# Feature table split as the mixing ends, weight chunks split inside the second transform, three fold buffers, and the rounding constant taken off on ScalarE

## The chip, the cores and the metric

The kernel is one program on one core of a Trainium2 chip. The metric is the device time of one execution in microseconds (us). Before the change three runs took 607.08, 607.72 and 609.77 us; their median is 607.72 us.

## The reference

Inputs are q, k, v of shape (2, 8, 768, 64), a few weight matrices, a number of sink tokens (4) and a window (128). With B = 2, S = 768, D = 512:

```python
# attention: scores of the last 128 keys and 4 sinks, softmax, times v -> x (B, S, D)
theta = x @ w_theta
zr, zi = x * cos(theta), x * sin(theta)
u = x + w_tok_r @ zr + w_tok_i @ zi              # mixing over tokens
x2 = u + maximum(u @ w_ch, 0)                    # channel product
u2 = x2 + real(fft(fft(x2, axis=1), axis=2))     # over tokens and features
un = (u2 - mean(u2)) / sqrt(var(u2) + 1e-6)
out = u2 + maximum(un @ w_ch1, 0) @ w_ch2        # feed-forward, hidden width 2048
```

## The kernel before, in words

Every large product runs in a 4-byte float format that TensorE reads rounded. To keep precision each operand is split in a rounded high part and a remainder (`_hi`, `_lo`), and each product is three matmuls: high by high, high by low, low by high. The helper `three` issues them, and every matmul of these products is recorded at line 1135. For data, ScalarE mostly writes the high part (a copy that rounds) and VectorE or GpSimd the remainder (a subtraction).

The work runs in stages, and each of the five engines has its own instruction list, written out in order; semaphores connect them. SP issues the loads.

- Attention, in 24 "duos" of two query tiles (to about 90 us of the trace).
- Mixing, 12 steps t (two batches of six token tiles). TensorE computes theta of a later tile (`angles`), turns x to tokens by features (`turn_x`), and multiplies z of tile t into banks 0 to 5 (`mix`). ScalarE adds a large constant to theta / 2 pi, so that the number of whole turns is rounded (`whole_turns`); VectorE takes the constant off again and reduces theta (`reduce`, lines 954 to 968), and after the sines VectorE and GpSimd make z. Before step 0, `begin_sums` waits for VectorE's reading of the theta banks, and `mix` for `z_lo`. At the end, ScalarE and VectorE split the sums in the banks into x_hi and x_lo (lines 760 and 1017).
- Channel product (`channel_mix`), four groups of four tiles, 12 matmuls a tile, in banks 6 and 7 in turn: a tile starts when VectorE's `ch_tile` two tiles before is done, which adds GpSimd's `sum_x`.
- First transform over tokens by parity: GpSimd folds each row block of x2 (`fold`: a sum and a difference), ScalarE rounds (`round_fold`), VectorE makes the remainder (`rest_fold`); the fold lies in one of two buffers `fold_f`, which is free again after `rest_fold`. `features(b)` multiplies the folds with the feature table `cd_hi`, `cd_lo`, in seven parts. The table arrives as half of itself (chunk `dft_d`); the other half is its mirror image, which ScalarE writes (`mirror_table`, `mirror_rest`), and GpSimd writes zeros in two columns.
- Second transform, six token tiles (`tokens(t)`): turns of x2, a cosine product with the table `cs`, a sine product. ScalarE copies both (`copy_parts`), GpSimd builds the mixed rows (`mixed_rows`, lines 638 to 642), VectorE adds them to the turned x2 (`sum_rows`, `u2`) and makes the mean. ScalarE sums the squares (`square_rows`, line 819).
- Normalised rows `un_f` (VectorE, line 1065) are turned by TensorE (`turn_un`, line 1314), and split again (ScalarE line 832, VectorE line 1073).
- Feed-forward, three chunks of 512 tokens. For each of 16 hidden tiles f, `up(c, f)` has 12 matmuls and `down(c, f - 2)` has 12. ScalarE writes `h_hi` (line 885), VectorE `h_lo` (line 1116). In the first chunk the weights are split as well: ScalarE casts chunk f + AHEAD (`split_hi`, line 312), GpSimd makes the remainders (`split_mlp`, line 326), SP then loads a new chunk into the slot of the stage. In the last four steps of a chunk the next chunk's rows are turned; `un_lo` of the second chunk lies where the weight stage is, and waits for the last split.

`ORDER` (line 371) sets the order of work on all engines from the channel product on: ch 0, ch 1, ch 2, features 0, ch 3, tokens 0, tokens 1, features 1, tokens 2 to 5. Buffers are placed by hand in the core's memory; areas are used again when their first content is dead, so a table can be written earlier only where its place is free earlier.

The loads of the tables and weights go through two stage slots: chunk c is loaded when chunk c - 2 has been split (line 439).

## Time and profile before

| | |
|---|---|
| median of three runs | 607.72 us (607.08 to 609.77) |
| the profiled execution | 610.25 us, span 608.3 us |
| TensorE busy | 578.8 us, 95% of the span |
| VectorE, ScalarE, GpSimd busy | 272.0, 208.6, 234.3 us |
| mean granted clock of TensorE | 0.976 |
| chain that ended last | 76% TensorE, 10% VectorE, 6% GpSimd, 5% issue |

The profile is one execution. PE is TensorE's matmuls, DVE is VectorE, ACT ScalarE, POOL GpSimd, SP the engine that issues loads. In a row, the tile written stands before the arrow and what is read behind it. A number in square brackets is the time that the engine stood idle before the instruction, and what ended it. Matmuls overlap, so the length of a piece of TensorE's work is best read from one start to the next. A granted clock of 1.00 is 2.4 GHz and one of 0.50 is 1.2 GHz.

### The profile page before, as it was taken

Reading aid. Unit: us, or ns where it says so; the run is one execution under the profiler, and the core shown is the slowest. Engines: PE = TensorE matmul, PEld = TensorE weight load, DVE = VectorE, ACT = ScalarE, POOL = GpSimd, SP = SyncE. Lnnn points to the kernel's source line nnn. Section 1 sums busy time; section 2 is a strip of 40 time slices with the busy share of each in tenths; the row PEclk is TensorE's granted clock in tenths of the full one; section 3 lists DMA queues with packets and bytes.
Section 4 is the critical chain, followed back from the end, with each engine's and each line's share of the span. In section 5 each row is a group of like instructions: output and inputs, shape, how many; then the busy total and the mean of one; then the engine's idle time right before and its main releaser. Section 6 shows DMA issues by size and latency. Waiting matters only on the chain.

```text
span 608.3 us, 8921 instructions
## 1 busy us (share of the span) xinstructions
PE 578.8 (95%) x3503; PEld 483.6 (79%) x3503; DVE 272.0 (45%) x564; ACT 208.6 (34%) x509; POOL 234.3 (39%) x253
## 2 busy tenths in 40 slices
PE   7989998999999999799988999969999999999997
PEld 4767777888888888699976888858888888888885
DVE  6999979867485536454543111212211123201112
ACT  5898954343143214223545333311111111101110
POOL 7899986443242325655346544430100000200000
PEclk8999998999999999989997999979999999999999
DMA  8999011300000020310002333300100000100001
GB/s 202 255 203 264 3 53 53 103 36 36 0 2 1 1 87 6 133 36 1 1 2 70 103 105 103 103 1 1 69 1 0 1 1 1 70 1 0 1 1 70
DMA packets 10058, 33.12 MB, mean 54 GB/s; under 512 B 1424, under 2 KB 2064, under 8 KB 10000
## 3 DMA queue, kind: packets, MB, share of 16 engines
q1 hardware_dynamic: 9216, 30.58, 17.8%
q0 software_dynamic: 480, 1.57, 0.7%
q8 instruction: 28, 0.46, 0.3%
q10 hardware_dynamic: 320, 0.39, 0.2%
q14 instruction: 14, 0.11, 0.1%
HBM read 29.39 MB, written 3.15 MB: 53 GB/s over the span
## 4 chain that ended last, share of the span: by engine, by line
PE 76%; DVE 10%; POOL 6%; issue 5%; ACT 2%; DMA 1%; ACTq 0%; DVEq 0%; POOLq 0%
PE banks L1135 74%; DVE e_sb L913 3%; DVE pt_own L941 2%; DVE pt_prev L942 1%; POOL x_lo L556 1%; POOL w_lo L326 1%; PE banks L1314 1%; POOL mixed L638 1%; DMA q_in<-qT 1%; POOL x_f L568 1%; DMA stage<-dft_s 1%; PE banks L1223 1%; POOL x L617 1%; POOL mixed L640 1%; ACT x_hi L760 0%
## 5 line engine op out<-in xcount | busy, mean ns | idle before, releaser
L1116 DVE SCALAR_TENSOR_TENSOR h_lo<-banks,h_hi 128x512 fp32r<-128x512 f32 x48 | 33.2, 691 | 202.1 <-ACT h_hi L885 202.1
L885 ACT ACTIVATE h_hi<-banks 128x512 fp32r<-128x512 f32 x48 | 28.7, 598 | 214.1 <-PE banks L1135 214.1
L1135 PE MATMUL banks<-un_hi,w_hi 128*128 128x512 f32 x192 | 76.5, 398 | 2.9 <-POOL w_lo L326 2.9
L1135 PE MATMUL banks<-w_hi,h_hi 128*128 128x512 f32 x192 | 76.4, 398 | 0.0
L1135 PE MATMUL banks<-un_lo,w_hi 128*128 128x512 f32 x192 | 76.2, 397 | 0.0
L1135 PE MATMUL banks<-un_hi,w_lo 128*128 128x512 f32 x192 | 75.8, 395 | 0.0
L1135 PE MATMUL banks<-w_lo,h_hi 128*128 128x512 f32 x192 | 75.4, 393 | 0.0
L1135 PE MATMUL banks<-w_hi,h_lo 128*128 128x512 f32 x192 | 75.3, 392 | 0.0
L326 POOL TENSOR_TENSOR w_lo<-stage_mlp,w_hi 128x512 fp32r<-128x512 f32 x32 | 40.7, 1293 | 39.2 <-ACT w_hi L312 39.2
L1135 PE MATMUL banks<-tok_hi,z_hi 128*128 128x512 f32 x192 | 51.0, 347 | 0.8 <-DVE z_lo L1002 0.8
L1135 PE MATMUL banks<-tok_lo,z_hi 128*128 128x512 f32 x192 | 50.7, 345 | 0.0
L1135 PE MATMUL banks<-tok_hi,z_lo 128*128 128x512 f32 x192 | 49.7, 340 | 0.0
L673 POOL DMA_INDIRECT out<-u,token_of x6 | 6.0, 999 | 111.4 <-DVE u L1128 110.5
L690 ACT ACTIVATE e_sb<-e_sb,negmax 128x260 f32<-128x260 f32 (+1 forms) x96 | 46.4, 486 | 4.8 <-DVE negmax L913 4.1
L1135 PEld LDWEIGHTS banks<-un_hi,w_hi 128*128 128x128 f32 x192 | 36.7, 191 | 11.2 <-POOL w_lo L326 3.3
L1135 PEld LDWEIGHTS banks<-un_hi,w_lo 128*128 128x128 f32 x192 | 36.8, 191 | 8.2
L1135 PEld LDWEIGHTS banks<-un_lo,w_hi 128*128 128x128 f32 x192 | 36.8, 191 | 7.8
L1135 PEld LDWEIGHTS banks<-w_hi,h_lo 128*128 128x128 f32 x192 | 36.3, 189 | 8.0
L1135 PEld LDWEIGHTS banks<-w_hi,h_hi 128*128 128x128 f32 x192 | 36.5, 190 | 7.5
L1135 PEld LDWEIGHTS banks<-w_lo,h_hi 128*128 128x128 f32 x192 | 36.5, 190 | 7.5
L1135 PE MATMUL banks<-k_in,q_in 64*128 64x260 f32 (+1 forms) x192 | 32.7, 424 | 5.2 <-DVE negmax L913 2.1
L913 DVE CUSTOM_DVE_ANT_0 e_sb<-banks,mask 128x260 f32<-128x260 f32 (+1 forms) x96 | 34.8, 400 | 4.8 <-PE banks L1135 4.7
(165 smaller groups left out, 1196.1 us busy)
## 6 DMA issues: line engine op xcount, KB each, us to landing
stage_mlp<-w SPq DMA_DIRECT2D x16, 512.0 KB, 3.3
v_sb<-v SPq DMA_DIRECT2D x8, 576.0 KB, 22.1
stage<-w_tok SPq DMA_DIRECT2D x6, 768.0 KB, 4.3
k_in<-kT SPq DMA_DIRECT2D x14, 198.0 KB, 15.3
q_in<-qT SPq DMA_DIRECT2D x14, 192.0 KB, 16.5
stage<-dft_s SPq DMA_DIRECT2D x3, 768.0 KB, 5.7
out<-u SPq DMA_DIRECT2D x5, 256.0 KB, 2.1
stage<-w_theta SPq DMA_DIRECT2D x2, 512.0 KB, 11.1
```

The lines of the kernel that those rows point to most:

```text
L326: last = nc.gpsimd.tensor_tensor(lo, src, hi.bitcast(F32), ALU.subtract)
L556: nc.gpsimd.tensor_tensor(duo_x(x_lo, d), x_t[:, d % 2], duo_x(x_hi, d).bitcast(F32), ALU.subtract).then_inc(xlo_done, 1)
L568: nc.gpsimd.tensor_tensor(xf_slot(t)[:], x_hi[b][:, :, cols].bitcast(F32), x_lo[b][:, :, cols].bitcast(F32), ALU.add).then_inc(xf_made, 1)
L617: nc.gpsimd.tensor_tensor(y, x_hi[b][:, m, cols].bitcast(F32), x_lo[b][:, m, cols].bitcast(F32), ALU.add).then_inc(x_summed, 1)
L638: nc.gpsimd.tensor_tensor(mx[:, 0:HALF_D].rearrange("p (i e) -> p i e", e=2), by_freq(c_part), by_freq(s_part), ALU.subtract)
L640: nc.gpsimd.tensor_tensor(mx[:, D:HALF_D:-1].rearrange("p (i e) -> p i e", e=2), by_freq(c_part), by_freq(s_part), ALU.add).then_inc(mixed ...
L690: last = nc.scalar.activation(e, e, ACT.Exp, bias=negmax[:, 2 * u + a:2 * u + a + 1], scale=-1.0, accum_out=rowsum[:, 2 * u + a, 0:1])
L885: nc.scalar.activation(h_hi[:, g % 3], bank[UP_BANK[g % 3]][:], ACT.Relu).then_inc(hhi_done, 1)
L913: last = nc.vector.tensor_tensor_reduce(out=e_sb[:, u % ER, a, 0:W], in0=bank[2 * (u % 2) + a][:, 0:W], in1=mask[:, min(j, 2), 0:W], scale ...
L941: nc.vector.tensor_tensor(pt_own[:, d % PTR, :, 0:n], rows, own_mask[:, kind, :, 0:n], ALU.mult)
L1116: nc.vector.scalar_tensor_tensor(out=h_lo[:, g % 3], in0=bank[UP_BANK[g % 3]][:], scalar=0.0, in1=h_hi[:, g % 3].bitcast(F32), op0=ALU.max ...
L1135: return pe.matmul(o, lhsT, rhs, start=start, stop=stop, skip_group_check=True)
```

## The change

Four things change. (1) ScalarE casts, mirrors and completes the feature table at the last mixing step, ahead of the splitting of the sums, and VectorE makes its remainder there; to allow this the tables are placed elsewhere, and the sums and folds on GpSimd are in another order. (2) The fold buffers are three instead of two, and `features` waits for the folds one by one in its first part. (3) The first two weight chunks of the feed-forward are split during the second features and tokens, a third one after tokens 3, and later ones three ahead; `square_rows` of tiles 2 to 5 move into the first four steps of the feed-forward and write their unused result to bank 7; `rest_un` and `normalise` stand ahead of `sum_rows`. (4) ScalarE subtracts the rounding constant in a second instruction.

```diff
--- before.py
+++ after.py
@@ -129,6 +129,8 @@
                 return A1 + f * WT
+            if f in (4, 7):
+                return B0 + 49152 + f // 7 * WT
             return A + (f - 2) * WT if f < 14 else A1 + (f - 12) * WT
@@ -175,6 +177,8 @@
         def w2_place(f):
+            if f < 2:
+                return A + (2 + 3 * f) * WT
             if f < 4:
@@ -194,16 +198,17 @@
-        fold_f = at("fold_f", C0 + 45056, [P, 2, 2, HALF_S])
...
+        FOLDS = 3
+        fold_f = at("fold_f", C0 + 46464, [P, FOLDS, 2, HALF_S])
@@ -371,7 +376,7 @@
         PARTS = 2 * NH + 1
-        AHEAD = 2
+        EARLY, AHEAD = 2, 3
         UP_BANK = (6, 4, 5)
@@ -621,10 +626,10 @@
                 pool.wait_ge(x2_done, b * 2 * ND + ND + m + 1)
-                if k >= 2:
-                    pool.wait_ge(foldlo_done, k - 1)
+                if k >= FOLDS:
+                    pool.wait_ge(foldlo_done, k - FOLDS + 1)
                 left, right = x2[:, b, m, S - 2:HALF_S - 1:-1], x2[:, b, m, HALF_S - 1:0:-1]
-                to = fold_f[:, k % 2]
+                to = fold_f[:, k % FOLDS]
                 nc.gpsimd.tensor_tensor(to[:, 0, 1:HALF_S], left, right, ALU.add)
@@ -642,23 +647,24 @@
-            for i in range(2 * ND):
+            for i in range(3 * ND):
                 sum_x(i)
+            for k in range(ND):
+                fold(k)
             pool.wait_ge(cd_made, 1)
...
             nc.gpsimd.memset(cd_hi[:, :, 1, 0:1].bitcast(F32), 0.0).then_inc(cd_made, 1)
-            for m in range(ND):
-                sum_x(2 * ND + m)
-            for k in range(ND):
-                fold(k)
             for m in range(ND):
...
                 mixed_rows(t)
-                if t >= B * NH - AHEAD:
-                    split_mlp(pool, t - B * NH + AHEAD)
+                if t == 1:
+                    for f in range(EARLY):
+                        split_mlp(pool, f)
+                if t == NH:
+                    split_mlp(pool, EARLY)
             pool.wait_ge(s_mm, B * NH)
@@ -702,6 +708,8 @@
                                      scale=INV_2PI).then_inc(turns_sem, 1)
+                act.wait_ge(turns_sem, 2 * t + 1)
+                nc.scalar.activation(turns[:, t % 2], turns[:, t % 2], ACT.Copy, bias=-MAGIC).then_inc(turns_sem, 1)
@@ -732,6 +740,20 @@
+            def mirror_table():
+                src = stage[first["dft_d"] % 2][:, 0:4 * HALF_D].rearrange("p (e k c i) -> p e k c i", e=2, k=2, c=2)
+                nc.scalar.copy(cd_hi[:, 2:4, :, 0:P], src[:, 0])
+                nc.scalar.mul(cd_hi[:, 2:4, :, P:HALF_D], src[:, 1], -1.0)
+                nc.scalar.copy(cd_hi[:, 2:4, 0, HALF_D:FREQ], src[:, 0, :, 1, 0:2])
+
+            def mirror_rest():
+
+                act.wait_ge(w_lo, first["dft_d"] + 1)
+                nc.scalar.copy(cd_lo[:, 2:4, :, 0:P], cd_lo[:, 0:2, :, 0:P].bitcast(F32))
+                nc.scalar.mul(cd_lo[:, 2:4, :, P:HALF_D], cd_lo[:, 0:2, :, P:HALF_D].bitcast(F32), -1.0)
+                nc.scalar.copy(cd_lo[:, 2:4, 0, HALF_D:FREQ],
+                               cd_lo[:, 0:2, 0, HALF_D:FREQ].bitcast(F32)).then_inc(cd_made, 1)
+
             for t in range(B * NS):
@@ -752,6 +774,10 @@
                         split_hi(act, first["ch"] + i)
+                    act.wait_ge(w_in[first["dft_d"] % 2], 16 * (first["dft_d"] // 2 + 1))
+                    mirror_table()
+                    split_hi(act, first["dft_d"])
+                    mirror_rest()
                 if s == 0 and b == 1 or t == B * NS - 1:
@@ -763,29 +789,15 @@
-
             def round_fold(k):
...
                 act.wait_ge(x2_done, b * 2 * ND + ND + m + 1)
-                if k >= 2:
-                    act.wait_ge(foldlo_done, k - 1)
-                nc.scalar.copy(fold_f[:, k % 2, :, 0], x2[:, b, m, ::1 - S]).then_inc(ends_copied, 1)
+                if k >= FOLDS:
+                    act.wait_ge(foldlo_done, k - FOLDS + 1)
+                nc.scalar.copy(fold_f[:, k % FOLDS, :, 0], x2[:, b, m, ::1 - S]).then_inc(ends_copied, 1)
                 act.wait_ge(ends_copied, k + 1)
                 act.wait_ge(fold_done, k + 1)
-                nc.scalar.copy(fold_hi[b][:, :, m], fold_f[:, k % 2]).then_inc(foldhi_done, 1)
+                nc.scalar.copy(fold_hi[b][:, :, m], fold_f[:, k % FOLDS]).then_inc(foldhi_done, 1)
@@ -816,7 +828,7 @@
                     act.wait_ge(stats_done, 2 * t + mirror)
-                    nc.scalar.activation(square[:], u2[:, n], ACT.Square, bias=less_mean[:, n:n + 1],
+                    nc.scalar.activation(square[:] if t < 2 else bank[7][:], u2[:, n], ACT.Square, bias=less_mean[:, n:n + 1],
                                          accum_out=squares[:, n:n + 1]).then_inc(stats_done, 1)
@@ -837,18 +849,13 @@
                         nc.scalar.copy(signs_r[0:1], signs[0:1]).then_inc(signs_made, 1)
-                        act.wait_ge(w_in[first["dft_d"] % 2], 16 * (first["dft_d"] // 2 + 1))
-                        mirror_table()
-                        split_hi(act, first["dft_d"])
                         split_hi(act, first["dft_s"])
...
                         split_hi(act, first["dft_s"] + 1)
-                        mirror_rest()
                         round_fold(0)
-                        round_fold(1)
                     elif n == 2:
-                        round_fold(2)
-                        round_fold(3)
+                        for m in range(1, ND):
+                            round_fold(m)
                         split_hi(act, first["dft_s"] + 2)
@@ -860,20 +867,19 @@
                             deviation(0)
+                        if n and i >= PARTS - EARLY:
+                            split_hi(act, first["mlp"] + i - PARTS + EARLY)
                 else:
...
                         square_rows(0)
-                    if n >= 3:
-                        square_rows(n - 1)
-                    if n >= B * NH - AHEAD:
-                        split_hi(act, first["mlp"] + n - B * NH + AHEAD)
                     for m in UN_AFTER.get(n, ()):
                         round_un(0, m)
-
-            square_rows(B * NH - 1)
+                    if n == NH:
+                        split_hi(act, first["mlp"] + EARLY)
+
             act.wait_ge(s_mm, B * NH)
@@ -885,6 +891,8 @@
                         split_hi(act, first["mlp"] + f + AHEAD)
+                    if c == 0 and f < B * NH - 2:
+                        square_rows(2 + f)
                     if c + 1 < NCH:
@@ -954,17 +962,15 @@
                 k, th = turns[:, t % 2], theta[:, t % 2]
-                dve.wait_ge(turns_sem, t + 1)
+                dve.wait_ge(turns_sem, 2 * t + 2)
                 if t >= 2:
                     dve.wait_ge(sines, t - 1)
-                nc.vector.tensor_scalar(k, k, -MAGIC, None, ALU.add).then_inc(reduce_step, 1)
-                dve.wait_ge(reduce_step, 4 * t + 1)
                 nc.vector.scalar_tensor_tensor(out=th, in0=k, scalar=-TWO_PI_HI, in1=theta_bank(t)[:],
                                                op0=ALU.mult, op1=ALU.add).then_inc(reduce_step, 1)
-                dve.wait_ge(reduce_step, 4 * t + 2)
+                dve.wait_ge(reduce_step, 3 * t + 1)
                 nc.vector.scalar_tensor_tensor(out=th, in0=k, scalar=-TWO_PI_LO, in1=th,
                                                op0=ALU.mult, op1=ALU.add).then_inc(reduce_step, 1)
-                dve.wait_ge(reduce_step, 4 * t + 3)
+                dve.wait_ge(reduce_step, 3 * t + 2)
                 nc.vector.tensor_scalar(th, th, PI_SAFE, -PI_SAFE, ALU.min, ALU.max).then_inc(reduced, 1)
@@ -990,7 +996,7 @@
                                                op1=ALU.mult).then_inc(reduce_step, 1)
-                dve.wait_ge(reduce_step, 4 * (t + 1))
+                dve.wait_ge(reduce_step, 3 * (t + 1))
                 if t >= 2:
@@ -1006,6 +1012,7 @@
                         split_lo(dve, first["ch"] + i)
+                    split_lo(dve, first["dft_d"])
                 if s == 0 and b == 1 or t == B * NS - 1:
@@ -1020,7 +1027,7 @@
                 dve.wait_ge(foldhi_done, k + 1)
-                nc.vector.tensor_tensor(fold_lo[b][:, :, m], fold_f[:, k % 2], fold_hi[b][:, :, m].bitcast(F32),
+                nc.vector.tensor_tensor(fold_lo[b][:, :, m], fold_f[:, k % FOLDS], fold_hi[b][:, :, m].bitcast(F32),
                                         ALU.subtract).then_inc(foldlo_done, 1)
@@ -1080,19 +1087,19 @@
                             ch_tile(n * ND + m)
-                        if n == 0 and m in (1, 3):
-                            split_lo(dve, first["dft_d"] + m // 2)
-                        if n == 1 and m == 0:
+                        if n == 0 and m == 3:
+                            split_lo(dve, first["dft_s"])
+                        if n == 1 and m == 1:
                             split_lo(dve, first["dft_s"] + 1)
-                        if n % 2 and m >= 2:
-                            rest_fold(n // 2 * ND + m - 2)
-                        if n == 2 and m < 2:
-                            rest_fold(m + 2)
+                        if n == 2:
+                            for k in ((0,), (1, 2), (3,), ())[m]:
+                                rest_fold(k)
                         if n == 2 and m == 3:
                             split_lo(dve, first["dft_s"] + 2)
+                        if n == 3 and m:
+                            rest_fold(ND + m - 1)
                     if n == 3:
-                        rest_fold(ND + 2)
-                        rest_fold(ND + 3)
+                        rest_fold(2 * ND - 1)
                 elif kind == "dft_d":
@@ -1100,11 +1107,11 @@
                 else:
-                    sum_rows(n)
                     for m in UN_AFTER.get(n, ()):
...
                             normalise(0, m + 2)
+                    sum_rows(n)
@@ -1208,7 +1215,7 @@
                 else:
-                    pe.wait_ge(reduce_step, 4 * (t - 1) + 2)
+                    pe.wait_ge(reduce_step, 3 * (t - 1) + 1)
                 for kt in range(ND):
@@ -1247,14 +1254,14 @@
                     pe.wait_ge(eye_rounded, 1)
-                    pe.wait_ge(reduce_step, 2)
+                    pe.wait_ge(reduce_step, 1)
                     pe.wait_ge(xtok_copied, 2)
...
                     elif d == 2:
-                        pe.wait_ge(reduce_step, 6)
+                        pe.wait_ge(reduce_step, 4)
                     for hl, x in enumerate((x_hi, x_lo)):
@@ -1336,7 +1343,6 @@
                     pe.wait_ge(ulo_done, U_PARTS * B)
-                pe.wait_ge(foldlo_done, ND * (b + 1))
                 for i in range(PARTS):
@@ -1352,6 +1358,8 @@
                     for kt in range(ND):
+                        if i == 0:
+                            pe.wait_ge(foldlo_done, ND * b + kt + 1)
                         width_ = HALF_D if cs else FREQ
...
```

## Rows read from the trace of the kernel before

**Rows 1.** timeline of PE: start us, length us, engine, line, operation, tiles, [idle before]

```profile
95.80 0.50 PE L1135 MATMUL banks<-x_hi,eye_r 128*128 128x512 f32 x1 [1.15 <-DVE theta L962]
...
97.82 0.75 PE L1135 MATMUL banks<-tok_hi,z_hi 128*128 128x512 f32 x1 [0.82 <-DVE z_lo L1002]
...
242.33 0.44 PE L1135 MATMUL banks<-x_hi,wch_hi 128*128 128x384 f32 x1 [1.04 <-DVE x L951]
...
257.31 0.44 PE L1135 MATMUL banks<-x_hi,wch_hi 128*128 128x384 f32 x1 [4.28 <-DVE x L951]
...
319.16 0.66 PE L1314 MATMUL banks<-eye_f,un_f 128*128 128x128 f32 x4 [2.50 <-DVE un_f L1065]
...
330.66 0.80 PE L1135 MATMUL banks<-un_hi,w_hi 128*128 128x512 f32 x1 [2.88 <-POOL w_lo L326]
...
404.75 1.08 PE L1314 MATMUL banks<-eye_f,un_f 128*128 128x128 f32 x4 [5.16 <-DVE un_lo L1073]
```

**Rows 2.** windows: stretch, length, busy us (instructions) of PE, PEld, DVE, ACT, POOL, clock, DMA

```profile
98.00:108.00 10.00, 10.00 (x49) 8.64 (x50) 9.86 (x9) 4.89 (x7) 6.31 (x4) 0.83 0.24 80
...
412.50:604.00 191.50, 191.50 (x852) 157.54 (x851) 36.53 (x57) 23.30 (x41) 6.00 (x6) 1.00 0.03 12
```

**Rows 3.** timeline of PE, first two channel tiles and the first transform's start

```profile
232.80 0.34 PE L1135 MATMUL banks<-x_hi,wch_hi 128*128 128x384 f32 x1
...
234.88 0.33 PE L1135 MATMUL banks<-x_hi,wch_hi 128*128 128x384 f32 x1
...
265.26 0.28 PE L1135 MATMUL banks<-cd_hi,fold_hi 128*128 128x258 f32 x1
```

**Rows 4.** timeline, DMA issues (last number: us to landing), and duration (min/median/max) by line

```profile
248.11 0.11 POOL L648 MEMSET cd_lo<- 128x4 f32 x1 [6.33 <-ACT cd_lo L777]
...
233.00 1.56 ACT L760 CAST x_hi<-banks 128x512 fp32r<-128x512 f32 x3 [15.36 <-PE banks L1135]
...
stage<-dft_d SPq DMA_DIRECT2D x1, 512.0 KB, 3.7
...
L617 POOL TENSOR_TENSOR x<-x_hi,x_lo x16: 1007/1026/1739, 233.1 to 265.8; 128x384 f32<-128x384 f32 x16
...
L1023 DVE TENSOR_TENSOR fold_lo<-fold_f,fold_hi x8: 947/1436/1790, 255.0 to 290.5; 128x768 fp32r<-128x768 f32 x8
```

**Rows 5.** timeline, the second transform from token tile 3 to its end

```profile
306.97 1.10 POOL L638 TENSOR_TENSOR mixed<-parts_sb 128x256 f32<-128x256 f32 x1 [11.42 <-ACT parts_sb L811]
...
310.54 0.08 DVE L1033 DVE_READ_ACCUMULATOR2_ANT u_sum<- 128x1 f32 x1
...
311.97 0.60 PE L1314 MATMUL banks<-eye_f,un_f 128*128 128x128 f32 x4
312.40 0.60 PE L1373 MATMUL banks<-eye_f,x 128*128 128x128 f32 x4
...
316.07 0.60 PE L1314 MATMUL banks<-eye_f,un_f 128*128 128x128 f32 x4
...
324.87 0.39 PE L1135 MATMUL banks<-un_hi,w_hi 128*128 128x512 f32 x1
```

**Rows 6.** timeline, first down-product of PE and h_hi of ACT late in chunk 0

```profile
339.12 0.39 PE L1135 MATMUL banks<-w_hi,h_hi 128*128 128x512 f32 x1
...
393.72 0.60 ACT L885 ACTIVATE h_hi<-banks 128x512 fp32r<-128x512 f32 x1 [3.82 <-PE banks L1135]
...
399.63 0.60 ACT L885 ACTIVATE h_hi<-banks 128x512 fp32r<-128x512 f32 x1 [3.80 <-PE banks L1135]
...
412.65 0.60 ACT L885 ACTIVATE h_hi<-banks 128x512 fp32r<-128x512 f32 x1 [6.19 <-PE banks L1135]
```

**Rows 7.** by line: the split of weights on ACT (mean ns) and on POOL (min/median/max)

```profile
L312 ACT CAST w_hi<-stage_mlp 128x512 fp32r<-128x512 f32 x32 | 18.1, 615 | 0.0
...
L326 POOL TENSOR_TENSOR w_lo<-stage_mlp,w_hi x32: 1262/1290/1441, 320.6 to 402.5; 128x512 fp32r<-128x512 f32 x32
```

**Rows 8.** by line: VectorE's subtraction of the constant, duration min/median/max

```profile
L960 DVE TENSOR_SCALAR turns<-turns x12: 412/1425/1510, 84.8 to 207.7; 128x512 f32<-128x512 f32 x12
```

29 lines of the change are left out of this document (9 added, 20 removed).

## The prediction

> **What bounds the kernel now.** I read the timeline of TensorE first, for every instruction with idle time ahead of it. After the attention part there are seven such places of note [rows 1]: two as the mixing starts (1.15 us for theta, 0.82 for z_lo), 1.04 and 4.28 in the channel product for x, 2.50 in the second transform for un_f, 2.88 as the feed-forward part starts, for a weight remainder, and 5.16 at the end of its first chunk, for un_lo. Everywhere else TensorE follows itself. Then the windows [rows 2]: in 191.5 us of uninterrupted matmuls its clock is 1.00, but 0.83 in the 10 us after the first two waits. The reader is to see that a wait is paid twice: once as idle time and once as matmuls at 1.2 instead of 2.4 GHz behind it. After the wait of 1.04 I saw no such fall (1.04 is about all that its tile comes late by); the waits of 2.50 us and over cost clearly more than their idle time, as the terms below show. So I price each wait by the distance between two starts of TensorE less the distance of the same work at full speed. Outside these waits the kernel is bound by its matmuls, whose number the change leaves alone.
>
> **The channel product and the feature table.** A tile is 12 matmuls of 384 columns, and two tiles start 2.08 us apart [rows 3]. Twelve tiles from 232.80 would end at 232.80 + 12 x 2.08 = 257.76; the first transform's first matmul is at 265.26. Loss: 7.50 us. What holds tile 9 back is a chain: GpSimd stands 6.33 us for cd_made before it may write two tiny zero columns, since ScalarE has its part of the table's remainder done only then, at 248.1 [rows 4]; GpSimd's third set of sums and its folds are queued behind that, VectorE waits for the first fold in its own order, and the finish of a tile stands behind it.
> The change moves the whole split of the table (five casts and negations of high parts, the remainder, three mirror instructions) to where ScalarE has been idle for 15.36 us before its next instruction at 233.00 [rows 4]. The table's transfer is issued as VectorE frees its slot, after the first channel-weight remainder, which I put 1 us behind the start of that idle time (217.6, so 218.7), and lands 3.7 us later [rows 4], near 222.5. By the durations of casts of its kind (0.62 us for 512 columns [rows 7]), ScalarE has four such and small ones before the remainder, 2.5 us, VectorE the remainder, 2.4 to 3, and ScalarE the mirror, 1.3: ready near 229.5, some 3.5 us before 233.00. The next transfer on SP's queue (the second dft_s chunk, which needs this slot of the stage) is then issued near 228 and no longer in the middle of the product, so the wait of ScalarE for it goes as well. Cost 0; if the table were later than 233, every further us would delay the rounding of the sums.
> What is late next? GpSimd now does 12 sums at 1.03 us from 233 on [rows 4], say to 246, then folds (two instructions of the same width each, so 2.05 by the same row). Folds 0, 1, 2 end near 252; fold 3 needs the first of the three buffers back, which VectorE gives after tile 8 (its matmuls end at 251.5) and one fold remainder, near 253. Fold 3 is written at 255.1, rounded by ScalarE near 256, and VectorE has remainders 1 and 2 and tile 10 to do before remainder 3. A remainder takes 0.95 to 1.79 us, 1.44 in the middle [rows 4]. With 1.44 the fourth is there at 259.3. TensorE, which now waits for each of the four in turn, wants it after nine matmuls of the first part, 257.76 + 1.1 = 258.9. New wait: 0.5 us; bounds 0 (all at 0.95) and 1.7 (all at 1.79). The two zero columns are now written after fold 3, near 255.3, before they are needed. For the second batch nothing is tighter than it was: its folds have the second product and two token tiles in front of them.
> The row shows that the same remainder takes either 0.95 or up to 1.79 us. The Trainium skill (SBUF — State Buffer, "Who interferes with whom") says that an instruction of VectorE with two SBUF inputs cannot run while a GpSimd instruction that reads SBUF holds the port they share. By it the remainders 1 to 3 all wait, as GpSimd goes straight on with sums, and the new wait is nearer to 1.7; with the shortest duration of the row it would be 0.
> Term: 7.50 - 0.5 = 7.0 us.
>
> **The second transform.** Tokens tile 4 starts at 312.40 and ends at 316.07, so a tile takes 3.67; the turn of un_f before it takes 0.43 (311.97 to 312.40) [rows 5]. From 316.07 two turns and tile 5 would take 0.86 + 3.67 = 4.53 and end at 320.60; the feed-forward part starts at 324.87 [rows 5]. Loss: 4.27. The reason is VectorE's order: the third and fourth normalised rows stand behind sum_rows of the tile before, which waits for GpSimd's mixed rows. The change puts remainder and normalise ahead of sum_rows, and takes square_rows of tiles 2 to 5 out of ScalarE's queue here, so un_f is there near 314.5. Next in line is tile 5's own wait for sum_rows of tile 3. The un_f that ended the wait at 319.16 [rows 1] was made behind it, with the mean and a remainder between, some 2 us, so sum_rows 3 ended near 317.1; TensorE would come at 316.93: 0.15 us of wait.
> What is added here is on GpSimd: the first two weight chunks (4 instructions of 1.29, 5.2 us [rows 7]) between mixed rows 1 and 2. ScalarE's halves are placed after parts 5 and 6 of the second features, near 302 to 304.4, so GpSimd is done near 308.1, where mixed rows 2 started at 306.97 after 11.42 us of idle time [rows 5]. From there to the end of sum_rows 2 it was 3.65 us (310.62 [rows 5]), so it now ends at 311.75; tile 4 wants it at 312.40. Slack 0.65: cost 0; with the 11.42 us of GpSimd idle before it, only a late cast of ScalarE could make it more, and I allow 1.1. The third chunk, before mixed rows 4, delays those by 0.8, and they are wanted only by the second up-product, over 2 us later.
> Term: 4.27 - 0.15 = 4.1 us; lower bound 3.
>
> **The start of the feed-forward part.** From 324.87 to the first down-product at 339.12 [rows 6] lie 36 matmuls. A step of 24 takes 5.91 - 0.43 = 5.48 (two h_hi starts at 393.72 and 399.63 [rows 6], with one turn between them), so 36 take 8.22 and the loss is 14.25 - 8.22 = 6.03: the 2.88 of wait and the half clock behind it. The cause: only one chunk and a half are split when the products start, because mixed rows 5 and the squares stand in front. With three chunks ready the first three up-products have their weights, and the fourth chunk is split 5 us before it is wanted. The eight squares moved here (a pair taken as three casts of 512 columns [rows 7], 1.8 us of ScalarE) make h_hi 1 and 2 late by up to 2.4 us, but h_lo 1 is first wanted by up-product 3, 3 us later. Its new target is bank 7, which nothing uses in these steps. Term: 6.0; lower bound 5.
>
> **The end of the first chunk.** h_hi steps are 5.91 apart and then once 399.63 to 412.65 = 13.02 [rows 6]: loss 7.11. un_lo of the next chunk lies on the weight stage, so its first remainder waits for the last split. With splits three ahead instead of two, the last one is issued one step (5.91) sooner, and the same 4.9 us after its h_hi un_lo is there near 398.7; TensorE wants it at 399.6. The wait of 5.16 goes and 0.9 is left in hand. Each stage slot is also loaded a step sooner, so the transfers keep their distance. Term: 7.1; lower bound 6.
>
> **The turns.** In steady mixing TensorE waits for nothing, and GpSimd, VectorE and ScalarE have time over; moving twelve instructions there from VectorE (0.41 us alone, 1.43 in the middle, 1.51 at most [rows 8]) to ScalarE (about 0.6, as other casts of 512 columns [rows 7]) is worth 0. It counts only as mixing starts: there VectorE's instruction, at its longest of 1.51 us since GpSimd is busy beside it, stands before both waits. The first (1.15) goes. For the second, z_lo, the following VectorE instructions now meet GpSimd's, and I give back 1.0 (the row's two lengths), so it comes 0.5 sooner. TensorE then has one gap of 0.82 + 1.15 - 0.5 = 1.5 in place of two [rows 1]. Between a gap of 1.04 that brought no slow clock and one of 2.50 that did, 1.5 is nearer to the first, so I take the 1.7 us that the clock of 0.83 over 10 us cost as gained too [rows 2]. Term: 2.2; bounds 0 and 3.7 (all idle time and the whole clock loss).
>
> **Sum.** 7.0 + 4.1 + 6.0 + 7.1 + 2.2 = 26.4 us. The profiled execution took 610.25 us for a span of 608.3; it becomes 583.8. It lay 2.5 above the median of the runs, 607.72, on which the forecast stands: 607.72 - 26.4 = 581.3, said as 581.5.
>
> **Rivals.**
> *The folds come late and the clock falls.* If remainder 3 is late by 1.7 or more, TensorE's new gap comes near those after which the clock fell, at about 1.6 more; likewise if tile 4 or 5 of the tokens waits for sums that the two weight chunks push back. One such place costs 1.2 + 1.6 = 2.8 more than forecast, both 5.6: 584.3 to 587. For it: GpSimd's sums go on beside the remainders; against: each place has a small price in the sum already. Chance 0.24.
> *One of the four waits stays whole.* For instance the last split is delayed by an ordering that I overlook: 4 to 7 us are kept, 585.5 to 588.6. Against it: each cause is plain in the queues. 0.06.
> *The start of mixing gives everything, and the small new waits do not come.* 1.5 + 0.65 more: 579.3. 0.08.
> *Slower than before.* ScalarE's queue at the end of mixing now holds a wait for the table's transfer and one for VectorE's remainder before the rounding of the sums. From 3.5 us of lateness on, every us is a us of TensorE in the channel product. It would have to be more than 30 us late, ready only near 260, to eat the gain: then about 610. Nothing in the transfer rows says so. 0.02.
> *The forecast*, 579.5 to 584: 0.60.
>
> The range is 577.5 to 588: the bounds of the prologue below, two small waits with a fallen clock above. A change of 0.5% (3 us) is what can be told from none; the cases give faster 0.97, within it 0.01, slower 0.02.
>
> **What would show it.** Right: no gap over 2 us on TensorE from 110 us on; the memset of cd_lo no longer waits; the table's casts before TensorE's last mixing matmul; the first transform about 24.96 us after the first channel matmul; h_hi of the last four steps of chunk 0 all 5.9 apart; no PE clock under 1.00 after the mixing. Wrong: a gap before the fourth fold of the first features part, or at token tile 4; a clock of 0.5 after the mixing starts; ScalarE rounding the sums later than with the mixing's last matmul; un_lo still released by a w_lo of GpSimd.

## The result, and the profile after

The kernel after takes 584.0 us in the median (583.27 to 584.82, four runs) where the kernel before took 607.46: ratio 0.961, 95% interval 0.958 to 0.963. The forecast was 581.5, in a range of 577.5 to 588. The profiled execution took 583.75 us, 26.5 less than the profiled one of before (forecast for that pair: 26.4), while the medians are only 23.5 apart. Where those 3 us are, by 2.5 of which the forecast fell short, is the main question below.

The page of the kernel after: busy times, the clock in 40 slices, the chain by engine.

```profile
PE 567.1 (97%) x3503; PEld 474.6 (82%) x3503; DVE 264.3 (45%) x552; ACT 215.6 (37%) x521; POOL 237.9 (41%) x253
...
PEclk9999999999999999999999999999999999999999
...
PE 86%; DVE 8%; issue 2%; POOL 1%; ACT 1%; DMA 1%; ACTq 0%; DVEq 0%
```

TensorE's share of the chain rose from 76 to 86%, and no slice is under 0.9 of the full clock. The waits of TensorE after the attention part, in the list of waits (total us, times, longest):

```profile
PE banks L1142 <- DVE z_lo L1008: 1.8, 1, 1.8
...
PE banks L1142 <- DVE fold_lo L1030: 0.5, 1, 0.5
PE banks L1381 <- DVE u_sum L1040: 0.3, 1, 0.3
```

Three stand there in place of the seven of [rows 1], the longest of them 1.8 us. The timeline of PE at the ends of the stages, which answers to [rows 1, 3, 5, 6] (start us, length, engine, line, operation, tiles, idle before):

```profile
96.88 0.62 PE L1142 MATMUL banks<-tok_hi,z_hi 128*128 128x512 f32 x2 [1.78 <-DVE z_lo L1008]
...
230.21 0.34 PE L1142 MATMUL banks<-x_hi,wch_hi 128*128 128x384 f32 x1
...
255.18 0.28 PE L1142 MATMUL banks<-cd_hi,fold_hi 128*128 128x258 f32 x1
...
256.93 0.39 PE L1142 MATMUL banks<-cd_hi,fold_hi 128*128 128x258 f32 x1 [0.50 <-DVE fold_lo L1030]
...
307.99 0.66 PE L1381 MATMUL banks<-eye_f,x 128*128 128x128 f32 x4 [0.27 <-DVE u_sum L1040]
...
311.71 0.39 PE L1142 MATMUL banks<-un_hi,w_hi 128*128 128x512 f32 x1
...
319.89 0.39 PE L1142 MATMUL banks<-w_hi,h_hi 128*128 128x512 f32 x1
```

From one start to another, this gives for the two profiled executions (the first steps of mixing are counted to the first `angles` matmul after them):

| stretch | before | after | saved | forecast |
|---|---|---|---|---|
| start of the third theta to first mixing matmul | 8.49 | 8.04 | 0.45 | 0.5 |
| first mixing product | 10.12 | 8.44 | 1.68 | 1.7 |
| rest of the mixing | 124.86 | 124.89 | 0 | 0 |
| channel groups 0 to 2 | 32.46 | 24.97 | 7.49 | 7.5 |
| first features | 10.12 | 10.86 | -0.74 | -0.5 |
| second features to first up-product | 32.29 | 28.51 | 3.78 | 4.1 |
| first up-product to first down-product | 14.25 | 8.18 | 6.07 | 6.0 |
| h_hi 12 to h_hi 15 of the first chunk | 24.87 | 17.78 | 7.09 | 7.1 |

The rest, the 185.51 us from h_hi 15 to the start of TensorE's last matmul, did not move. The sum of the stretches is 25.8, where the forecast for them was 26.4; another 0.5 is the attention part, which the change does not touch (the third theta starts at 88.84 in place of 89.33), and the last 0.2 lies outside these stretches. So the agreement of 26.5 with 26.4 is in part luck: the terms came out 0.6 short in sum, and the difference between two executions, which has nothing to do with the change, made up for it.

What stands where the wait of 4.28 us was: timeline of ScalarE, GpSimd and VectorE around the table and the folds, to be read beside [rows 4].

```profile
219.37 0.62 ACT L745 CAST cd_hi<-stage 128x512 fp32r<-128x512 f32 x1 [4.55 <-DMA stage<-dft_d]
...
224.23 0.18 ACT L754 CAST cd_lo<-cd_lo 128x4 fp32r<-128x4 f32 x1
...
230.41 2.06 ACT L786 CAST x_hi<-banks 128x512 fp32r<-128x512 f32 x4 [6.00 <-PE banks L1142]
...
250.70 1.00 POOL L633 TENSOR_TENSOR fold_f<-x 128x383 f32<-128x383 f32 x1 [1.27 <-DVE fold_lo L1030]
...
252.60 0.11 POOL L655 MEMSET cd_lo<- 128x4 f32 x1
...
253.41 1.77 DVE L1030 TENSOR_TENSOR fold_lo<-fold_f,fold_hi 128x768 fp32r<-128x768 f32 x1
```

The table is cast from 219.37 and its mirror ends at 224.4; ScalarE then still idles 6.00 us before the sums. GpSimd waits 1.27 us for the first of the three buffers to come back, the zero columns follow the folds at 252.60, and the third remainder takes 1.77 us. The fourth therefore comes 0.5 us late for TensorE, as forecast. Of the remainders 1 to 3, put at 1.44 us each, the first two were long (3.49 us together) and the last took 1.30; the wait of 1.7 us that the prediction gave for three long ones did not come.

And the end of the first chunk, which answers to the last three rows of [rows 6]: h_hi 12, the last split, un_lo, h_hi 13 and 15.

```profile
374.50 0.60 ACT L891 ACTIVATE h_hi<-banks 128x512 fp32r<-128x512 f32 x1 [3.82 <-PE banks L1142]
...
377.44 1.28 POOL L331 TENSOR_TENSOR w_lo<-stage_mlp,w_hi 128x512 fp32r<-128x512 f32 x1
378.83 0.69 DVE L1080 TENSOR_TENSOR un_lo<-banks,un_hi 128x512 fp32r<-128x512 f32 x1 [2.56 <-POOL w_lo L331]
...
380.43 0.60 ACT L891 ACTIVATE h_hi<-banks 128x512 fp32r<-128x512 f32 x1 [3.83 <-PE banks L1142]
...
392.28 0.60 ACT L891 ACTIVATE h_hi<-banks 128x512 fp32r<-128x512 f32 x1 [4.86 <-PE banks L1142]
```

un_lo ends at 379.5, 0.9 us before h_hi 13 starts; in [rows 1] TensorE stood 5.16 us for it. Its start is still released by a w_lo of GpSimd, which the prediction had named as a sign of being wrong; it was no such sign, since the release now comes in time.

### The profile page after: what moved, and what is told of

Its sections match the earlier page's. It is cut to its first block, busy times and chain, and to the rows that moved or that the text cites. A ratio compares the mean times of both kernels' runs of the same rounds, so it can differ in the third digit from the quotient of the medians.

```text
span 582.0 us, 8919 instructions
## 1 busy us (share of the span) xinstructions
PE 567.1 (97%) x3503; PEld 474.6 (82%) x3503; DVE 264.3 (45%) x552; ACT 215.6 (37%) x521; POOL 237.9 (41%) x253
## 4 chain that ended last, share of the span: by engine, by line
PE 86%; DVE 8%; issue 2%; POOL 1%; ACT 1%; DMA 1%; ACTq 0%; DVEq 0%
PE banks L1142 83%; DVE e_sb L921 3%; DVE pt_own L949 1%; DVE pt_prev L950 1%; PE banks L1230 1%; DMA q_in<-qT 1%; PE banks L1321 1%; DVE fold_lo L1030 1%; POOL p_sb L554 0%; POOL e_sb L540 0%; DVE u L1135 0%; PE banks L1381 0%; PE banks L1384 0%; PE banks L1178 0%; ACT e_sb L696 0%
## 5 line engine op out<-in xcount | busy, mean ns | idle before, releaser
L1142 PE MATMUL banks<-un_hi,w_hi 128*128 128x512 f32 x192 | 75.1, 391 | 0.0
L1142 PE MATMUL banks<-un_lo,w_hi 128*128 128x512 f32 x192 | 75.0, 391 | 0.0
## 6 DMA issues: line engine op xcount, KB each, us to landing
q_in<-qT SPq DMA_DIRECT2D x14, 192.0 KB, 15.9
```

The lines of the kernel that those rows point to most:

```text
L1142: return pe.matmul(o, lhsT, rhs, start=start, stop=stop, skip_group_check=True)
```

## The experiments

Each run shared its chip with runs of the kernel before. Medians in us, with the ratio to before and its 95% interval:

| kernel | median | ratio to before |
|---|---|---|
| before, again | 608.45 | 1.000 (0.999 to 1.001) |
| after, constant on VectorE | 584.49 | 0.961 (0.958 to 0.963) |
| before, constant on ScalarE | 609.07 | 1.002 (1.000 to 1.004) |
| after, table late | 586.7 | 0.964 (0.961 to 0.966) |
| after, zero columns early | 584.84 | 0.961 (0.959 to 0.964) |
| after, two fold buffers | 585.25 | 0.962 (0.959 to 0.964) |
| after, sums first | 589.07 | 0.968 (0.964 to 0.971) |
| after, squares back | 586.04 | 0.962 (0.960 to 0.965) |
| after, two ahead | 596.6 | 0.979 (0.976 to 0.982) |
| after, again | 585.23 | 0.961 (0.959 to 0.964) |
| z_lo first | 583.5 | 0.958 (0.955 to 0.961) |
| z_lo first, folds spread | 582.83 | 0.957 (0.954 to 0.959) |

### Where the missing 2.5 us are

The kernel before, run again and profiled again:

> The kernel before, unchanged, for a second profile. Theory (the shortfall of 2.5 us against the forecast lies in the execution that was profiled, whose clock falls cost more than those of a usual run): the time is 607 to 608 us, and its profile shows the same seven waits, 24 to 25 us of loss at the four large ones within 1.5, but one of the clock falls, most likely that behind the first mixing matmuls, shorter or missing by 1.5 to 2.5 us in sum. Rival (the profiled execution was usual, and the kernel after has a cost of 2.5 us that I did not see): the losses are again 26 to 27 us in sum, with the clock at 0.83 in the 10 us behind the start of the mixing.

Median 608.45 us (606.64 to 609.88), profiled execution 609.88. Both profiled executions of before, 610.25 and 609.88, thus lie 1.4 to 2.8 us above the medians beside them. The second has the same seven waits, the first mixing product in 10.00 us, and the four large terms at 32.96, 32.34, 14.13 and 24.83 us. So the theory's expectation (a fall shorter or missing in this second profile) was not met; this profile by itself agrees with the rival. But its mean granted clock was 0.978, and that of the first 0.976, and these are low ones: of the 53 executions of the kernel before that ran in the rounds of the experiments (this profiled one among them), 28 had a mean clock of 0.987 to 0.989, with a median of 607.45 us, and 11 had 0.979 or less, with a median of 610.1. Both profiles happened to be of dear executions. The next two kernels show where such an execution pays more.

```diff
 # the kernel after, constant on VectorE again (the reverse edit in the kernel before)
-nc.scalar.activation(turns[:, t % 2], turns[:, t % 2], ACT.Copy, bias=-MAGIC).then_inc(turns_sem, 1)
+nc.vector.tensor_scalar(k, k, -MAGIC, None, ALU.add).then_inc(reduce_step, 1)
```

> The kernel after, with the rounding constant taken off by VectorE again, all else kept. Theory: the two waits at the start of the mixing return (about 1.1 and 0.8 us in place of 1.8), with or without a slow clock behind them: 0.2 to 2.7 us slower than after, 584.2 to 586.7 us. Rival (in the median the instruction is worth nothing, since the slow clock is an accident of one execution): within 0.5 us of after.

> The kernel before with only the rounding constant moved to ScalarE. Theory: 0.2 to 2.7 us faster than before, one wait for z_lo of 1.8 us in place of two, nothing else changed. Rival: within 0.5 us of before.

After with the constant on VectorE: 584.49 us, beside 584.0 and 585.23 of the kernel after. Before with the constant on ScalarE: 609.07, beside 608.45, where its theory had 0.2 to 2.7 us less. In time the edit is worth nothing that these runs can tell, and the rival holds. Its two waits are back all the same, in the list of waits of the kernel after with the constant on VectorE:

```profile
PE banks L1142 <- DVE theta L968: 1.2, 1, 1.2
...
PE banks L1142 <- DVE z_lo L1008: 0.8, 1, 0.8
```

but its first mixing product took 8.59 us, with no slow clock. The opposite is seen in the kernel with the table late, whose mixing is that of the kernel after, with the one gap of 1.78 us. Its window of 10 us behind the start (length, PE busy, clock, DMA):

```profile
98.00:108.00 10.00, 10.00 (x49) 0.83 0.25 80
```

The same window of the kernel after:

```profile
98.00:108.00 10.00, 10.00 (x56) 1.00 0.28 85
```

Over all profiles, the first mixing product was slow (10.0 to 10.1 us instead of 8.4 to 8.6) in two of three with the two old gaps (before, before again; not constant on VectorE), in two of nine with the one gap of 1.8 (table late, squares back), and in neither of two with a gap of 1.0. So a gap of 1.8 us can be followed by a fall of the clock or not, and the 1.7 us that I counted as saved comes and goes from one execution to the next; that the odds are better with one gap is possible, but these fourteen profiles do not settle it.

The profile of before with the constant on ScalarE holds the other half of the answer. It is of an execution of 607.20 us with a mean clock of 0.987, as the cheaper half of before's executions have. Its first mixing product took 8.59 us. At the start of the feed-forward part TensorE waited 2.84 us for the weight remainder, as before, and then, which was not expected, a second time:

```profile
328.29 0.50 PE L1135 MATMUL banks<-un_hi,w_hi 128*128 128x512 f32 x1 [2.84 <-POOL w_lo L326]
...
332.97 0.50 PE L1135 MATMUL banks<-un_hi,w_hi 128*128 128x512 f32 x1 [1.67 <-POOL w_lo L326]
```

The 10 us behind the first of these waits, and the same stretch in the first profile of before (length, PE busy, clock, DMA):

```profile
328.00:338.00 10.00, 8.04 (x34) 1.00 0.46 144
...
330.00:340.00 10.00, 9.34 (x28) 0.66 0.32 105
```

The clock did not fall here, and from first up- to first down-product it took 13.32 us, 0.9 less than the 14.25 of the profile that was priced. The first product and this stretch together are 2.5 us cheaper than in that profile (1.5 and 0.9). That is the size of what was missing. The kernel is not quite that of before, and it is one profile, so that the cheaper executions of before lack just these two falls is likely and not shown. A cost of the kernel after that I did not see, the rival, appears in no stage beyond the 0.74 us of the first features.

The kernel after, again:

> The kernel after, unchanged, beside the others on the same chip. Theory (the forecast took a clock fall at the start of the mixing as saved by the change, but it comes or stays away by chance with either form): 583.5 to 585 us, with stages after the mixing equal to the first profile within 0.1 us, and the first mixing product in either 8.4 to 8.6 or about 10.1 us. Rival: the first product always 8.4 to 8.6 us in the kernel after.

585.23 us (584.31 to 586.02), a little above the expected band of 583.5 to 585, beside a median of 608.71 for before on that chip, so the same ratio. Its stages agree with the first profile within 0.15 us.

### The table, the order of GpSimd, and the third buffer

```diff
 # table late: ScalarE's and VectorE's part of the table back inside the channel product
-                    mirror_table()
-                    split_hi(act, first["dft_d"])
-                    mirror_rest()
...
+                        mirror_table()
+                        split_hi(act, first["dft_d"])
...
+                        mirror_rest()
```

> The kernel after, but the feature table is cast, completed and mirrored where it was, inside the channel product; GpSimd keeps the new order (twelve sums, four folds, then the zero columns), the folds three buffers. Theory (the table is what has to be early): TensorE waits before the first transform for the zero columns and the mirror or VectorE falls behind in the tiles; 3 to 7 us slower than after, 587 to 591 us. Rival (it was only GpSimd's wait for the table that held the folds back, and its new order alone removes it): within 1.5 us of after, 583 to 585.5 us.

586.7 us (585.19 to 586.94), between the two bands. By the median it is 2.2 over the 584.49 of the kernel after with the constant on VectorE on the same chip, short of the theory's 3 to 7; by the stages, the rival is right about the large wait: channel groups 0 to 2 took 26.30 us, 1.33 more than after, and nothing else of the code's doing changed. The old small wait is back, the large one is not:

```profile
97.08 0.61 PE L1141 MATMUL banks<-tok_hi,z_hi 128*128 128x512 f32 x2 [1.78 <-DVE z_lo L1008]
...
241.56 0.44 PE L1141 MATMUL banks<-x_hi,wch_hi 128*128 128x384 f32 x1 [1.04 <-DVE x L959]
```

In its profiled execution (586.86) the slow clock at the start of the mixing is in the time as well, 1.6 us.

```diff
 # zero columns early: GpSimd's old order, with the table early
-            for i in range(3 * ND):
+            for i in range(2 * ND):
                 sum_x(i)
-            for k in range(ND):
-                fold(k)
             pool.wait_ge(cd_made, 1)
...
+            for m in range(ND):
+                sum_x(2 * ND + m)
+            for k in range(ND):
+                fold(k)
```

> The kernel after (table early), but GpSimd writes the two zero columns where it did before, after eight sums, and not after the folds. Theory now (the large wait of the channel product had two sufficient cures, since GpSimd only stood for the mirror of the table: an early table, or the zero columns behind the folds): the early table alone suffices, so the same as after, 583.5 to 584.5 us, channel groups 0 to 2 in 24.97 us. Rival (the order matters by itself): the wait for x comes back, 588 us or more.

584.84 us (584.41 to 585.67), groups 0 to 2 in 24.97 us, features in 10.86: the profile of the kernel after. The expected band was missed by 0.3 us, as for the unchanged kernel. So the wait of 4.28 us had two cures, each sufficient: GpSimd's sums and folds had only to be kept from standing behind the mirror. The early table is worth 1.3 us besides, in the one profile that shows it, by taking VectorE's remainder of it (3.33 us with the table late) from between two tiles.

```diff
-        FOLDS = 3
+        FOLDS = 2
```

> The kernel after with two fold buffers. Theory: fold 2 waits for remainder 0 and fold 3 for remainder 1; fold 3 ends 2 to 3 us later, TensorE waits 1.3 to 2 us longer in the first features, and in part of the runs the clock falls behind it: 585.3 to 587.5 us. Rival (folds have slack, the third buffer is worth nothing): within 0.5 us of after.

585.25 us (585.11 to 585.7). The profile shows 1.4 us more between the channel product's start and the features (26.37 us). The two waits:

```profile
256.93 0.36 PE L1142 MATMUL banks<-cd_hi,fold_hi 128*128 128x258 f32 x1 [1.25 <-issue]
...
258.71 0.39 PE L1142 MATMUL banks<-cd_hi,fold_hi 128*128 128x258 f32 x1 [0.46 <-DVE fold_lo L1030]
```

The first is for the zero columns: fold 3 waits for its buffer and takes longer, and GpSimd writes them at 256.7 instead of 252.6. The wait has the size that the theory had (1.3 to 2 us), in another place than expected, and the rival's "worth nothing" is wrong by the trace. In time the kernel cannot be told from the one with early zero columns on the same chip (584.41 to 585.67, a median 0.4 us lower); the clock did not fall behind the new wait in this profile.

### The second transform

```diff
 # sums first
+                    sum_rows(n)
                     for m in UN_AFTER.get(n, ()):
                         rest_un(0, m)
                         if m < 2:
                             normalise(0, m + 2)
-                    sum_rows(n)
```

> The kernel after, with VectorE's sum_rows again ahead of the remainder and the normalising. Theory: un_f of row 3 comes behind sum_rows 3 as before, TensorE waits 2.3 to 2.6 us for it, less the 0.3 it now waits for the sums, and the clock falls behind that: stage from the second features to the first up-product 32.2 instead of 28.5 us, 3 to 4 us slower than after, 587 to 588 us. Rival (it was the squares in ScalarE's queue that made un_f late): within 1 us of after.

589.07 us (587.05 to 590.17), 4.2 over the kernel with early zero columns on the same chip; second features to first up-product 32.09 us, 3.6 more than after. The theory holds: the order on VectorE carries nearly the whole term.

```profile
244.24 0.44 PE L1142 MATMUL banks<-x_hi,wch_hi 128*128 128x384 f32 x1 [0.67 <-DVE x L959]
...
311.19 0.76 PE L1321 MATMUL banks<-eye_f,un_f 128*128 128x128 f32 x4 [2.27 <-DVE un_f L1072]
```

The upper row is something else: a wait of 0.67 us in the channel product, whose code is that of the kernel after. It is seen in this profile and in that of two ahead, 0.95 us in all each time, and in no other kernel with this code. In these two profiles VectorE's remainder of a chunk of the table `cs` took 3.80 us at this place, and 1.86 in that of the kernel after; what lengthened it was not tried.

```diff
 # squares back
+                    if n >= 3:
+                        square_rows(n - 1)
...
-                    if c == 0 and f < B * NH - 2:
-                        square_rows(2 + f)
```

> The kernel after, with square_rows of tiles 2 to 5 back between the token tiles (written to the old target in place of bank 7). Theory: un_hi of row 1 comes 1.8 us later, VectorE stands at its remainder and sum_rows 3 ends 1 us later, and un_hi of rows 2 and 3 stand behind the squares of tile 3: 1 to 2.5 us slower than after, 585 to 586.5 us. Rival (the squares were harmless): within 0.5 us of after.

586.04 us (585.09 to 587.59). Second features to first up-product took 29.27 us, 0.76 more than after, at the place expected:

```profile
311.50 0.66 PE L1382 MATMUL banks<-eye_f,x 128*128 128x128 f32 x4 [0.75 <-DVE u_sum L1041]
```

against 0.3 in the kernel after. The slow clock at the start of the mixing is in this profile too (first product 10.10 us) and is not the squares' doing; their part is 0.9 us by the stages (0.76 and 0.10), just under the 1 to 2.5 expected and above the rival's 0.5.

### The splits, two ahead

```diff
-        EARLY, AHEAD = 2, 3
+        EARLY, AHEAD = 2, 2
 # and the third chunk is no longer split after tokens 3, on GpSimd and on ScalarE
```

> The kernel after with the weight splits two ahead instead of three in the feed-forward part (the first two chunks still split in the tokens, the third with the first step). Theory: the last split is one step later, TensorE waits 5.2 us for un_lo and pays the clock behind it (steps 12 to 15 of chunk 0 in 24.9 instead of 17.8 us), and the third up-product waits 1 to 2 us for its weights: 8 to 10.5 us slower than after, 592 to 595 us. Rival (the early chunks shift all later splits as well): within 3 us of after.

596.6 us (595.68 to 597.81): 11.4 slower than the kernel after beside it, more than the 8 to 10.5 expected. The wait for un_lo is back at its old 5.16 us; steps 12 to 15 took 24.52 us. The wait for the third chunk's weights, though, was 3.09 us and not 1 to 2:

```profile
317.31 0.60 ACT L887 ACTIVATE h_hi<-banks 128x512 fp32r<-128x512 f32 x1 [3.81 <-DVE u_sum L1036]
...
321.64 0.79 PE L1138 MATMUL banks<-un_hi,w_hi 128*128 128x512 f32 x1 [3.09 <-POOL w_lo L331]
...
392.90 1.09 PE L1317 MATMUL banks<-eye_f,un_f 128*128 128x128 f32 x4 [5.16 <-DVE un_lo L1076]
```

I had overlooked that ScalarE's first h_hi waits for the last sum_rows (upper row: 3.81 us idle, released by VectorE), and the cast of the chunk stands behind it. From first up- to first down-product it took 14.00 us, 5.8 more than after. Three ahead with one chunk split in the tokens is thus worth both of the last two terms. The profile also has the chance wait of the channel product, 0.95 us. What the first two chunks' early split is worth by itself was not tried.

### A faster version

```diff
 # z_lo first: in reduce(t), behind the first instruction
+                if t == 1:
+                    rest_z(0)          # z_lo of step 0, which stood behind reduce(1)
 # folds spread
-                        if n == 2:
-                            for k in ((0,), (1, 2), (3,), ())[m]:
-                                rest_fold(k)
+                        if n == 1 and m == 3:
+                            rest_fold(0)
+                        if n == 2 and m < 3:
+                            rest_fold(m + 1)
```

> The kernel after; at the start of the mixing VectorE makes z_lo of step 0 right behind the first instruction of the reduction of tile 1, ahead of the other two. Theory: GpSimd's half of z_lo is then the last one, and the wait of 1.8 us shrinks to 0.8 to 1.1: 0.5 to 1 us faster than after. Rival: VectorE's and GpSimd's subtractions now run in the same moment and hold each other, and nothing is gained.

> As the run before (z_lo first), and VectorE makes the remainder of fold 0 after tile 7 and then one after each of the tiles 8, 9 and 10, so the buffer for fold 3 is free a tile earlier. Theory: the wait of 0.5 us and the slow first part of the first features go (10.86 to 10.1 us), 0.7 us faster than the run before, 1.2 to 1.7 faster than after: 582.3 to 583 us. Rival: the earlier remainder pushes tile 8's finish back and TensorE waits there instead: same as the run before or slower.

583.5 us (582.8 to 583.78) and 582.83 us (581.48 to 583.41), beside 585.23 (584.31 to 586.02) for the kernel after: 0.3 and 0.4% faster, and neither's runs overlap with it. For the first that is 1.7 us by the medians, more than the 0.5 to 1 expected; by its profile the way to the first mixing matmul is 0.7 us shorter, and nothing else changed. The two differ by 0.7 us, as expected, but their runs overlap. The start of the mixing in the first of them:

```profile
94.78 0.69 DVE L964 TENSOR_TENSOR z_lo<-z_f,z_hi 128x512 fp32r<-128x512 f32 x1 [0.52 <-ACT z_hi L771]
94.82 1.78 POOL L600 TENSOR_TENSOR z_lo<-z_f,z_hi 128x512 fp32r<-128x512 f32 x1
...
96.70 0.58 PE L1148 MATMUL banks<-tok_hi,z_hi 128*128 128x512 f32 x2 [1.03 <-issue]
```

VectorE's subtraction is done at 95.5 and GpSimd's, begun in the same moment, at 96.6; the gap is 1.0 in place of 1.8. With the folds spread the first features take 10.08 us in place of 10.86, and TensorE's only wait left after the mixing's start is 0.28 us.

## Why the prediction was right, and where it was not

- The four large waits. Right in size in the pair of profiles, and in cause but for the first: 7.49, 3.78, 6.07 and 7.09 us measured against 7.5, 4.1, 6.0 and 7.1. Pricing a wait from start to start, with the slow clock behind it, is what gave the sizes: the waits by themselves are 15.9 us [rows 1], the loss was 24.9. Three ahead and the order of VectorE were tested by taking them back, and each brought its term back (two ahead: 6.7 and 5.8 us; sums first: 3.6 us). That a wait of 2.50 us or more always pays the clock as well was too strong: behind 2.84 us it did not fall in one profile of three, so the 6.0 us at the start of the feed-forward part is 5.1 against that execution.
- The channel product. The loss and the new wait were right (0.5 us, 0.74 by the features' length). The reason was told too narrowly: I put it to the early table, but GpSimd's new order alone removes the large wait too (table late: 1.33 us of 7.49 came back).
- The second transform. 3.78 for 4.1: TensorE waits 0.27 us at tile 5 where I had 0.15, and the squares' move carries about 0.8 of it.
- The start of the mixing. This is the step that failed. The wait came out as worked out (0.45 us for 0.5, one gap of 1.8 where I had 1.5). The 1.7 us for the clock were there in the pair of profiles, but that was luck: the clock falls or does not fall behind either form, and moving the constant back cost nothing that the times show. "1.5 is nearer to 1.04 than to 2.50" took a chance event for a threshold.
- From the profiled execution to the median. I priced the terms in an execution 2.5 us dearer than the median and took the whole sum off the median; this is why 584.0 came out 2.5 above 581.5, at the very edge of the 579.5 to 584 given as the forecast's case. Without the 1.7 us, and counting the new waits as measured, the stages give 24.1 us (7.49 - 0.74 + 3.78 + 6.07 + 7.09 + 0.45), and with the 5.1 us of the cheaper execution in place of 6.07 they give 23.2. The medians are 23.5 apart. That before's runs spread over 606 to 611.5 us and those of after over 583.3 to 586.0 goes with this: with fewer waits there are fewer places where the clock may fall.

The rival that came nearest is the one of the late folds: its wait came, at its small price, and without a fall of the clock in any profile.

## What to carry to other kernels

On a kernel bound by TensorE, price each of its waits from start to start against the same work at full speed, and add the terms: between two profiled executions this sum held within 0.4 us per stage. But whether the clock falls behind a wait differs from one execution to the next: here it fell behind 1.8 us in two profiles of nine, and stayed up behind 2.84 us in one of three. So look at two or three profiles before a fall goes into the sum, compare the mean clock of the profiled execution with that of the other runs, and do not take a loss seen in one execution off the median of others. When several edits remove one wait, undo them one at a time: two of them may each have been enough.

## What the runs showed of the hardware

VectorE's part of z_lo, unchanged in code, took 0.68 us in every one of its twelve instances before; by line, duration min/median/max:

```profile
L1002 DVE TENSOR_TENSOR z_lo<-z_f,z_hi x12: 678/682/692, 97.1 to 215.8; 128x512 fp32r<-128x512 f32 x12
```

and in the kernel after, where the subtraction of the constant ahead of it is gone and most of them start while GpSimd makes its part (at 123.04 us, for instance, 0.3 us behind GpSimd's start):

```profile
L1008 DVE TENSOR_TENSOR z_lo<-z_f,z_hi x12: 677/1781/1793, 96.2 to 213.0; 128x512 fp32r<-128x512 f32 x12
```

It is the constant's move that does it: the median is 0.684 us in the kernel after with the constant back on VectorE, and 1.788 us in the kernel before with the constant on ScalarE. VectorE was relieved of 13 us (twelve instructions of 1.09 us in the mean), but its busy time fell by 7.7 us only, from 272.0 to 264.3. The Trainium skill (SBUF — State Buffer, "Who interferes with whom") says that an instruction of VectorE with two SBUF inputs contends with a GpSimd instruction that reads SBUF. The trace agrees: 1.78 us beside GpSimd's subtraction, 0.68 without it. In the steady mixing it cost nothing, as TensorE waits for neither.

ScalarE's squares take slightly less time when their unused result goes to a PSUM bank (by line, count, busy us, mean ns):

```profile
L831 ACT ACTIVATE banks<-u,less_mean 128x512 f32<-128x512 f32 x8 | 5.5, 691 | 0.1
L831 ACT ACTIVATE square<-u,less_mean 128x512 f32<-128x512 f32 x4 | 2.9, 726 | 2.4 <-DVE less_mean L1061 2.4
```

0.691 against 0.726 us. The Trainium skill (ScalarE: Activation LUTs, "Step-by-step: what each stage is for") calls PSUM the destination of lower latency for ScalarE; the trace agrees, by 0.03 us. With the squares back between the token tiles and all twelve written to SBUF, each took 0.723 to 0.730 us, which points to the target and not to the place in the order.
